# First sum of v on the PE, two-tensor small steps on the VectorE, and gate values laid out tile by tile

**Profile.** One profiled execution on the slowest core, in us unless ns is written; L12 is line 12 of the kernel. 1 busy time (PEld: TensorE's weight loads), 2 busy tenths in 40 slices (PEclk: granted clock), 3 DMA queues, 4 the chain that ended last, 5 costly groups with the idle time before them and its releaser, 6 DMA issues.

```text
span 759.2 us, 15799 instructions
## 1 busy us (share of the span) xinstructions
PE 701.4 (92%) x4903; PEld 567.1 (75%) x4904; DVE 490.5 (65%) x960; ACT 342.2 (45%) x564; POOL 195.2 (26%) x263
## 2 busy tenths in 40 slices
PE   4778898799999999999999888999999999999993
PEld 2556666677887788887778676788888888888882
DVE  8889996796689887889888768213436314645110
ACT  4455766543446262646444330124446425555221
POOL 5767874101112112121211001011222221222111
PEclk9987999999999999999999999899999999999997
DMA  9773437787147545447544404314445614651100
GB/s 312 264 252 96 131 86 231 270 314 298 41 154 228 184 133 171 149 155 234 180 152 152 139 15 156 122 44 152 149 152 185 209 41 153 204 203 39 43 28 17
DMA packets 47016, 118.44 MB, mean 156 GB/s; under 512 B 6079, under 2 KB 6079, under 8 KB 46528
## 3 DMA queue, kind: packets, MB, share of 16 engines
q1 hardware_dynamic: 35984, 88.49, 34.9%
q0 software_dynamic: 7200, 22.55, 8.6%
q10 hardware_dynamic: 3792, 6.87, 2.4%
HBM read 100.84 MB, written 18.09 MB: 157 GB/s over the span
## 4 chain that ended last, share of the span: by engine, by line
PE 61%; DVE 19%; issue 9%; ACT 3%; DVEq 2%; POOL 2%; DMA 1%; ACTq 0%; POOLq 0%
PE psum L1243 16%; PE psum L1215 14%; PE psum L1221 8%; PE psum L1248 8%; DVE w_lo L808 4%; PE psum L1230 3%; DVE psum L966 3%; PE psum L1201 2%; PE psum L1144 1%; DVE l_now L966 1%; DMA staged<-in_moe_w 1%; DVE hid_lo L955 1%; PE psum L1064 1%; DVE x_lo L949 1%; PE psum L1178 1%
## 5 line engine op out<-in xcount | busy, mean ns | idle before, releaser
L808 DVE TENSOR_TENSOR w_lo<-staged,w_hi 128x1024 f32 (+1 forms) x128 | 148.1, 1219 | 25.8 <-issue 23.2
L1243 PE MATMUL psum<-w_hi,hid_hi 128*128 128x512 f32 x352 | 141.7, 402 | 4.5 <-ACT hid_hi L651 2.9
L955 DVE TENSOR_TENSOR hid_lo<-psum,hid_hi 128x1024 fp32r<-128x1024 f32 x44 | 53.7, 1220 | 140.6 <-ACT hid_hi L651 140.6
L1215 PE MATMUL psum<-w_hi,x_hi 128*128 128x512 f32 x352 | 142.5, 405 | 1.9 <-ACT x_hi L630 1.6
L1215 PE MATMUL psum<-w_lo,x_hi 128*128 128x512 f32 x352 | 139.9, 398 | 0.0
L1243 PE MATMUL psum<-w_lo,hid_hi 128*128 128x512 f32 x352 | 137.9, 392 | 0.0
L601 ACT ACTIVATE w_hi<-staged 128x1024 f32 (+1 forms) x128 | 125.5, 1049 | 8.2 <-DMA staged<-in_moe_w 5.7
L624 ACT ACTIVATE y_sb<-psum,gate_list 128x512 f32<-128x512 f32 x44 | 30.3, 690 | 201.4 <-PE psum L1248 198.3
L966 DVE CUSTOM_DVE_ANT_0 psum<-y_sb,wg 128x512 f32<-128x512 f32 x168 | 109.8, 724 | 0.0
L1221 PE MATMUL psum<-w_hi,x_lo 128*128 128x512 f32 x352 | 90.0, 398 | 3.4 <-DVE x_lo L949 3.4
L644 ACT ACTIVATE hid<-psum 128x1024 f32<-128x1024 f32 x44 | 45.2, 1028 | 102.0 <-PE psum L1221 101.3
(11 more groups left out here) (189 smaller groups left out, 879.8 us busy)
## 6 DMA issues: line engine op xcount, KB each, us to landing
staged<-in_moe_w SPq DMA_DIRECT2D x128, 512.0 KB, 5.4
y_rows<-y_sb POOLq DMA_DIRECT2D x22, 256.0 KB, 4.7
v_win<-in_v_windows SPq DMA_DIRECT2D x20, 256.0 KB, 2.8
kT<-in_k_cols SPq DMA_DIRECT2D x16, 296.0 KB, 6.7
qT<-in_q_cols SPq DMA_DIRECT2D x16, 288.0 KB, 7.5
x_rows<-x_out ACTq DMA_DIRECT2D x18, 256.0 KB, 3.4
staged<-in_v_alone SPq DMA_DIRECT2D x4, 640.0 KB, 5.5
staged<-in_v_both SPq DMA_DIRECT2D x4, 512.0 KB, 6.7
```

The costliest lines, as they stand in the source:

```text
L808: w.tensor_tensor(w_lo[:, at], staged[:, c * PIECE:(c + 1) * PIECE], w_hi[:, at].bitcast(F32), ALU.subtract).then_inc(lo_done[half], 1)
L955: w.tensor_tensor(lo, psum[:, 2:4, :], hi.bitcast(F32), ALU.subtract).then_inc(hT_lo, 1)
L1215: m.matmul(psum[:, c, :], x_hi[:, i, :], wt[:, o:o + 512], start=(i == 0 and wt is w_hi), stop=False)
L1243: m.matmul(psum[:, 5, :], hid_hi[:, i, :], wt[:, o:o + DM], start=(i == 0 and wt is w_hi), stop=False)
```

**Timings so far.**

| | before |
|---|---|
| time, median of 3 runs | 763.08 us |
| the profiled execution | 760.9 us |
| its span | 759.2 us |
| PE busy | 701.4 us (92%) |
| VectorE (DVE) busy | 490.5 us (65%) |
| ScalarE (ACT) busy | 342.2 us (45%) |
| GpSimd (POOL) busy | 195.2 us (26%) |
| chain that ended last | PE 61%, DVE 19%, issue 9%, ACT 3% |
| mean granted clock of the PE | 0.972 of full speed |

**Reference program.**

```python
def _attn_ref(q, k, v):
    ...
    q_d = q.reshape(B, H, Sd, factor, D).mean(axis=3)
    k_d = k.reshape(B, H, Sd, factor, D).mean(axis=3)
    v_d = v.reshape(B, H, Sd, factor, D).mean(axis=3)
    out_d = sm_attn(q_d, k_d, v_d)
    out_up = np.repeat(out_d, factor, axis=2)
    mask = np.abs(pos[:, None] - pos[None, :]) < factor
    ...
    return (out_up + out_local).astype(np.float32)

def _moe_ref(x, w_gate, w_output_gate, w1, w2):
    logits = x @ w_gate
    e_idx = np.argmax(logits, axis=1)
    ...
    for e in range(E):
        mask = e_idx == e
        h = np.maximum(x[mask] @ w1[e], 0.0)
        ye = h @ w2[e]
        out[mask] = gate_w[mask, None] * eom[mask, e, None] * ye
    return out
# the second layer is the same without eom; x passes from one to the next
```

**Patch.** The first batch's v is summed on the PE by products with the identity that add up in PSUM, and the VectorE copies the sums out. The three copies that build the mask are made by ScalarE, and the mask's edges are set in slot 2. The VectorE's scaling of the pooled maxima and its addition of a small constant to the pooled sums take a second tensor instead of a constant. The gate and token values of both routings lie in a buffer of their own, tile by tile, with the columns of one tile side by side; ScalarE copies the chosen places into it. On the PE the second tile's transposes come ahead of the gate lists. In layer 1 the low parts of the next weights are made after the second tile's steps instead of before them. Two scratch buffers share the room of a third. The hunks left out hold the new semaphores and constants (`minus_scale` and `eps` are filled on the VectorE) and names.

```diff
 W1_SIZE, W2_SIZE = KD * F, KF * DM
 SLOT = W1_SIZE + W2_SIZE
 CHUNKS = -(-N // P)
-PAIR, TAKEN, GATE, TOKEN = 0, 2, 3, 6
+PAIR, CHOSEN = 0, 2
+TAKEN, GATE, TOKEN = 0, 1, 4
 STATIC, ROWS = 4, 2
 PACK = 32
 PIECES = 8
...
@@ -196,17 +199,18 @@
             return routing.enter_context(nc.sbuf_tensor(name, shape, dt))
 
         row_hot = sb_routing("row_hot", [P, NTILE, P], BF16)
-        values = sb_routing("values", [P, 8, NCOL, NTILE], BF16)
+        late_values = sb_routing("late_values", [P, NTILE, 6, NCOL], BF16)
+        values = sb_routing("values", [P, 3, NCOL, NTILE], BF16)
         gate_b = sb_routing("gate_b", [P, 3, NTILE], BF16)
         gate_rest = sb_routing("gate_rest", [P, NTILE])
         r_a = sb_routing("r_a", [P, E * NTILE])
-        bef = sb_routing("bef", [P, E * NTILE])
+        bef = sb_routing("bef", [P, E * NCOL])
         expd = sb_routing("expd", [P, E * NTILE])
-        z_all = sb_routing("z_all", [P, E * NTILE])
+        z_all = bef
         onehot = sb_routing("onehot", [P, E * NTILE])
         so_far = sb_routing("so_far", [P, E * NTILE])
         place = sb_routing("place", [P, NTILE, E + 1])
-        e_cmp = sb_routing("e_cmp", [P, NCOL, E])
+        e_cmp = bef[:, :].rearrange("p (n e) -> p n e", e=E)
         routing.close()
 
         wg2 = sb("wg2", [P, E, DM])
...
@@ -424,7 +432,7 @@
 
             def sum_v(b, step):
 
-                done = 5 * b - 3 if b else 0
+                done = 5 * (b - 1)
                 total = v_sum_alone[:, b % 2, :]
                 if step == 0:
                     pool.wait_ge(v4_in, 32 * b + 32)
@@ -459,7 +467,8 @@
                 if order.unit(k - 1):
                     normalise(k - 1)
                 for b, step, _ in order.v_steps[k]:
-                    sum_v(b, step)
+                    if b:
+                        sum_v(b, step)
 
             for layer in range(2):
                 (src_ready, gathered, x_in_tr, _, _, _, _, _, _, _, _, y_ev, y_stored, _) = in_layer[layer]
...
@@ -531,6 +540,14 @@
             act.dma_start(wg1[:, :, 0:2 * E], w_gates1.rearrange("(k p) e -> p k e", p=P)).then_inc(wg_in, 16)
             act.dma_start(wg2_cols[:, :, :], w_gate2.rearrange("(k p) e -> p k e", p=P)).then_inc(wg_in, 16)
 
+            act.wait_ge(band_done, 2)
+            a.activation(mask[KS:, 0, 0:KS], mask_hi[KS:, :], ACT.Copy).then_inc(mask_copied, 1)
+            act.wait_ge(mask_copied, 1)
+            a.activation(mask[:, 0, KS:], mask[:, 0, 0:KS], ACT.Copy).then_inc(mask_copied, 1)
+            act.wait_ge(mask_copied, 2)
+            a.activation(mask[:, 1:3, :], mask[:, 0, :].unsqueeze(1).to_broadcast([P, 2, 2 * KS]),
+                         ACT.Copy).then_inc(mask_copied, 1)
+
             def probs_out(k):
                 act.wait_ge(bank_full, k + 1)
                 if k >= 2:
@@ -608,6 +625,8 @@
                 if layer == 0:
                     split_high(0, 0, 0)
                     split_high(1, 0, 0)
+                act.wait_ge(tiles_chosen, layer + 1)
+                a.activation(late_column(TAKEN, T), values[:, CHOSEN, :, 0:T], ACT.Copy).then_inc(taken_copied, 1)
                 (_, gathered, x_in_tr, x_split, _, h_mm, h_ev, h_tr, hT_hi, _, y_mm, y_ev, y_stored, l_step) = in_layer[layer]
 
                 def y_out(j):
...
@@ -706,11 +728,13 @@
                 w.tensor_copy(from_row[:, :], from_row_i[:, :]).then_inc(tok_table, 1)
                 w.tensor_scalar(tile_end[:, :], iota_row[:, 0:NCOL], float(P), None, ALU.mult).then_inc(tok_table, 1)
                 restart_at_tiles(TOK_TILES)
-                dve.wait_ge(band_done, 2)
+                for s in range(2):
+                    for rows in range(2):
+                        w.memset(select[rows * KS:(rows + 1) * KS, s:s + 1], float(rows == s)).then_inc(selected, 1)
+
+            def mask_edges():
+                dve.wait_ge(mask_copied, 3)
                 lower, higher = slice(0, KS), slice(KS, P)
-                chain.link(w.tensor_copy(mask[higher, 0, 0:KS], mask_hi[higher, :]))
-                chain.link(w.tensor_copy(mask[:, 0, KS:], mask[:, 0, 0:KS]))
-                chain.link(w.tensor_copy(mask[:, 1:3, :], mask[:, 0, :].unsqueeze(1).to_broadcast([P, 2, 2 * KS])))
                 first, last = slice(0, BAND), slice(S + BAND - (SUBS * UNITS_A_BATCH - 1) * QS, KS)
                 for kind, rows, cols in ((1, lower, first), (2, higher, last)):
                     for r in range(2):
@@ -727,19 +751,15 @@
                                 qT[:, pair, b * S:(b + 1) * S].rearrange("p (j f) -> p j f", f=FACTOR),
                                 X_AXIS, ALU.add).then_inc(pooled, 1)
 
-            def sum_first_v():
-                dve.wait_ge(v4_in, 32)
+            def first_v_out():
                 dve.wait_ge(v_cleared, 1)
-                for f in (1, 2):
-                    chain.link(w.tensor_tensor(raw_both[:, 0, :], raw_both[:, 0, :], raw_both[:, f, :], ALU.add))
+                dve.wait_ge(v_first, 1)
+                w.tensor_copy(v_sum_alone[:, 0, :], psum[0:KEYS_ALONE, alone_bank, :]).then_inc(v_pooled, 1)
                 for s in range(2):
                     rows, cols = slice(s * KS, (s + 1) * KS), slice(s * D, (s + 1) * D)
-                    part = [raw_both[rows, f, :].rearrange("p (a d) -> p a d", a=HP) for f in (0, 3)]
-                    ins = w.tensor_tensor(v_sum_both[rows, 0, :, cols], part[0], part[1], ALU.add)
+                    ins = w.tensor_copy(v_sum_both[rows, 0, :, cols],
+                                        psum[rows, both_bank, 0:DM // 2].rearrange("p (a d) -> p a d", a=HP))
                 ins.then_inc(v_pooled, 1)
-                for s in range(2):
-                    for rows in range(2):
-                        w.memset(select[rows * KS:(rows + 1) * KS, s:s + 1], float(rows == s)).then_inc(selected, 1)
 
             def maxima(k):
 
@@ -749,7 +769,7 @@
                 if order.unit(k, "pooled"):
                     banks, top = pooled_scores(k), dmax[:, k % RING, :, :]
                     chain.link(w.tensor_reduce(top, banks.rearrange("p s c n -> p c s n"), X_AXIS, ALU.max))
-                    w.tensor_scalar(top, top, -SCALE / FACTOR ** 2, None, ALU.mult).then_inc(s_read, 1)
+                    w.tensor_tensor(top, top, minus_scale[:, :, :], ALU.mult).then_inc(s_read, 1)
                     return
                 i = order.units[k][1]
                 kind = {0: 1, UNITS_A_BATCH - 1: 2}.get(i % UNITS_A_BATCH, 0)
@@ -764,7 +784,7 @@
                 dve.wait_ge(s_exp, k + 1)
                 if order.unit(k, "pooled"):
                     total = dsum[:, k % RING, :, :]
-                    chain.link(w.tensor_scalar(total, total, EPS, None, ALU.add))
+                    chain.link(w.tensor_tensor(total, total, eps[:, :, :], ALU.add))
                 else:
                     total = row_sum[:, k % RING, :]
                     chain.link(w.tensor_reduce(total.rearrange("p (b r) -> p b r", r=2), by_head(prob[k % RING][:, :, :]),
@@ -781,7 +801,7 @@
                                 d_out[:, :, at // FACTOR:(at + n) // FACTOR].unsqueeze(3).to_broadcast(
                                     [P, HP, n // FACTOR, FACTOR]), ALU.add).then_inc(out_read, 1)
 
-            dve.wait_ge(consts, 2 * RING)
+            dve.wait_ge(consts, 2 * RING + 2)
             w.memset(wg1[:, :, 2 * E:], 0.0).then_inc(wg_padded, 1)
             tables()
             pool_pair(0, 0)
@@ -795,8 +815,10 @@
                     add_pooled(k - TURN - 1)
                 if order.unit(k + 2, "pooled"):
                     pool_pair(*order.units[k + 2][1:])
+                if k == 2:
+                    mask_edges()
                 if k == 3:
-                    sum_first_v()
+                    first_v_out()
 
             def split_low(half, n, slot):
 
...
@@ -859,6 +881,7 @@
                 chain.link(w.tensor_copy(pos_row[:, 0:T], pos_i[:, 2, 0:T]))
 
                 chain.link(w.tensor_tensor(chosen, tile_no[:, :, 0:T], over_columns(pos_tile[:, 0:T]), ALU.is_equal))
+                w.sem_inc(tiles_chosen, 1)
                 w.tensor_tensor(values[:, PAIR, :, 0:T], chosen, over_columns(from_tile[:, 0:T]),
                                 ALU.mult).then_inc(pairs_ready, 1)
                 w.tensor_scalar(values[:, PAIR + 1, :, 0:T], chosen, from_row[:, :], None,
@@ -881,9 +904,11 @@
 
                 def plan_tiles():
 
-                    chain.link(w.tensor_tensor(e_cmp[:, :, :], tile_end[:, :].unsqueeze(2).to_broadcast([P, NCOL, E]),
+                    if layer == 0:
+                        dve.wait_ge(z_ready, 1)
+                    chain.link(w.tensor_tensor(e_cmp, tile_end[:, :].unsqueeze(2).to_broadcast([P, NCOL, E]),
                                                end.unsqueeze(1).to_broadcast([P, NCOL, E]), ALU.is_ge))
-                    chain.link(w.tensor_reduce(e_of[:, 0, :], e_cmp[:, :, :], X_AXIS, ALU.add))
```

(49 more changed lines are left out.)

**Forecast.** Bounds: VectorE in attention (57 to 102 us), GpSimd's v sum around 22 us, PE in the mixture layers apart from routing. 1.9 - 1 + 5 + 2.8 - 0.9 = 7.8 us off 763.08 gives 755.3 us, range 750 to 760.

**Effect.** Slower: a run takes 2.7% more time than it did.

The changed kernel takes 783.35 us (median of 6 runs, 779.49 to 785.01) beside 762.93 us before: a ratio of 1.0266, interval 1.0244 to 1.0289. It is 20.4 us slower.

The account below looks back on a forecast made before the run.

Parts of the forecast that it names:

- The scattered writes: Routing: strided VectorE writes, 0.85 us for two, may become 1.6; about 2 us lost over five writes in layer 1.
- The gain that the layout was to bring: Routing of layer 1: 25 list products fall from 6.95 to 3 us, transposes (0.85 us) move ahead; net 2.8 us gained.
- What follows in layer 0: Routing of layer 0: the same writes come ahead of the low parts that release the next weights' transfer; 0.9 us lost.
- The first sum of v: Attention, PE instead of GpSimd: 7.5 us plus about 1.5 of copies, ending close to where it does now; 1 us lost.
- strongest way to a slower kernel: PE's v sum takes 12 us, holding scores back 4 to 5; freed waits become PE and ScalarE waits: 765.5 us; slower 0.07.
- The small steps with two tensors: VectorE, 32 small tensor_scalar steps: as two-tensor steps they no longer wait for GpSimd; 5 us counted as gained.
- The mask on ScalarE: Head: three mask copies leave the VectorE, first q and k landed by about 4.5 us; about 1.9 us gained.
- The later low parts of layer 1: Layer 1: moving the later low parts of the next weights costs nothing.

**Why the prediction was wrong.**

It forecast 755.3 us, 7.8 us faster; the kernel took 783.35 us, 20.4 us slower. The main cause is the new layout of the gate and token values: the VectorE now writes 2-byte values that aren't neighbours, and 650 of them take 3.16 us instead of 0.50. With the old layout put back alone the kernel took 768.68 us, 14.7 us less. The second cause is the first sum of v on the PE, about 4 to 7 us. With both undone it took 761.99 us beside 764.03 for the kernel before (ratio 0.999, 0.9966 to 1.0013).

**The scattered writes (the step that failed most).** The prediction saw them and put them on the path in both layers, but priced them at 0.8 us each, 2 us over the five of layer 1 and 0.9 over the three of layer 0. No row for a scattered 2-byte write stood behind that price. The trace before had scattered f32 writes beside dense steps of the same width (duration ns min/median/max; the smaller form is the minimum, the larger the maximum):

```profile
L829 DVE TENSOR_TENSOR r_a<-logits,r_col x2: 402/496/591, 135.6 to 444.4; 128x144 f32<-128x144 f32 x1, 128x200 f32<-128x200 f32 x1
L831 DVE SCALAR_TENSOR_TENSOR bef<-r_a,first_wins x2: 309/338/368, 136.0 to 445.0; 128x144 f32<-128x144 f32 x1, 128x200 f32<-128x200 f32 x1
```

At 200 values that is 1.1 ns a value more, an estimate of 0.7 us more for 650; the writes took 2.7 us more. The trace after shows 14.2 us instead of 2.2 in layer 1 and 6.3 instead of 1.1 in layer 0, so 12.0 and 5.2 us lost. With the VectorE's and ScalarE's loops turned on the same layout, so that the writes lie side by side and the reads 50 bytes apart, a step took 1.26 us and the kernel 771.22 us; with the writes 52 instead of 312 bytes apart a step took 3.23 us and the kernel 782.16 us. So it is the writes, and the distance makes no difference between these two. The Trainium skill, SBUF — State Buffer, section Door 1: The DMA port swizzle, says that SBUF has 16-byte lines and that each access that crosses to a new one pays a penalty. The near-equal times at 52 and 312 bytes agree; here writes 52 bytes apart cost far more than reads 50 bytes apart (3.23 against 1.26 us).

**The gain that the layout was to bring.** The 25 products that list the gates and tokens of layer 1 were forecast at 3 us and took 3.43 instead of 6.95; the transposes, 0.85 us, did move ahead. This step held. It saved 4.4 us in a place where the writes lost 12.0: the routing of layer 1 lost 7.6, where a gain of 2.8 was forecast.

**What follows in layer 0.** The prediction passed the writes' delay on to the next weights one to one, 0.9 us. The writes' 5.2 us came out larger: the next expert's weights landed 12.99 instead of 10.09 us after their buffer was free, and after a pause of 5.2 us instead of 0.4 the PE ran its next transposes at a granted clock of 0.50 and the products behind them at 0.81, both at 1.00 before, which cost 1.6 us. The filler products, which only keep the PE busy ahead of the first tile, had cost 1.2 us more (7.31 instead of 6.16 us, mean granted clock 0.61 instead of 0.72); they come before the writes, and with the writes 52 bytes apart they took 5.80 us, so the layout doesn't explain them. With the old layout alone the transposes and products were back at 1.09 and 3.86 us and the landing at 10.13 us. But with both parts undone they took 1.72 and 4.70 us and the landing 12.2 us, at the total of the kernel before. So how much the landing and the clock add to the writes' own 5.2 us isn't settled.

**The first sum of v.** It was forecast at 7.5 us plus 1.5 of copies, ending close to where GpSimd's ended, at a cost of 1 us. It took 10.27 us on the chain, from 14.95 to 25.21: 3.34 ns for each of 3,072 f32 columns (four of 512 and four of 256), inside the price range of 5.3 to 12 us that the prediction gave, and about twice the 1.74 ns of its fast row (144 columns in 0.25 us). The price was too low, and the forecast counted only when the sum would end; that the scores behind it wait it kept for its way to a slower kernel. The scores behind it in the PE's program waited, so the VectorE stood idle for 9.8 us, and the first masked scores came at 26.79 instead of 21.77 us. 3.9 us of that were left at the end of attention in the traces. Work was moved from an engine that could run beside the others to the one whose order the others follow. With the old sum put back alone the kernel took 779.41 us, 3.9 us less, with intervals that just overlap; on the old layout, putting it back too took the kernel from 768.68 to 761.99 us, with intervals that lie apart. The prediction's strongest way to a slower kernel had this mechanism, and at 765.5 us it left out the writes.

**The small steps with two tensors (failed).** 5 us were to be gained, because the mask addition, also a two-tensor step, never waits for GpSimd. But that step has one input in PSUM. With both in SBUF the small steps wait all the same: one started 0.06 us after a GpSimd addition and ended with it, 1.23 us later, where an undisturbed one takes 0.16. On the kernel before alone the edit gave 762.71 us beside 762.81. The Trainium skill, SBUF — State Buffer, SBUF: two separate sides, says so: a VectorE step with two SBUF inputs and a GpSimd step that reads SBUF exclude each other. The trace agrees.

**The mask on ScalarE (right in kind, too large).** 1.9 us were to be gained on the belief that the first q and k had landed by 4.5 us. The first q landed at 5.0 us, and the first pooling began at 5.06 instead of 6.46 us, 1.4 us earlier; the second waited for the second q, landed at 6.64 us, and began 1.1 us earlier. In the changed kernel the wait for the sum of v came behind it and outweighed the gain. With the layout and the sum undone and the mask left on ScalarE, the PE's first product with the sum of v began at 21.63 instead of 22.55 us: 0.9 us were left there, too little to show in that kernel's time.

**The later low parts of layer 1.** Forecast as free; the run with layout and sum undone kept this order and was not slower.

**What to carry to other kernels.**

When a layout is turned for the reader, price the writer by a row of the same width and the same step: here PE reads became 3.5 us cheaper and 2-byte writes that are not neighbours 12 us dearer on the same path, and turning the writer's loops alone took back 12 us of 20. Before an engine is relieved of a task, look at what it would wait for next: part of the mask's copies only hid transfers, and GpSimd's sum only became a longer one on the engine that all the others follow. A wait for another engine doesn't go away because the instruction has another name: look where the operands of the undisturbed sister lie. Here the step with one input in PSUM took 0.68 us beside a GpSimd addition, and the small steps with all inputs in SBUF waited in both forms.

**What was not expected of the hardware.**

- 2-byte writes of the VectorE that are not side by side take 3.16 us for 650 values at 312 bytes apart and 3.23 us at 52 (4.9 and 5.0 ns each), against 0.50 us side by side; ScalarE takes 3.05 us against 0.75 for such a copy. 200 scattered f32 values took 0.59 us, against 0.37 for a dense step of that width. Whether the width of the value makes the difference wasn't isolated.
- The PE ran the products of the sum of v without a pause from 14.7 us: 1.06 us for one pass of 512 f32 columns, started every 0.85 us, the same for all eight such passes. Of equal groups of 32 small products right behind them, the first took 1.13 us and the second 0.69:

```profile
25.13 1.13 PE L1089 MATMUL psum<-kT,qT 64*64 64x64 f32 x32
...
27.72 0.69 PE L1089 MATMUL psum<-kT,qT 64*64 64x64 f32 x32
```

  So the pace rose only between them, and the steady pace before it was, by this, the slow one. The granted clock reads 1.00 in all of these stretches (14 to 36 us), so up to there only the pace of equal products shows the level. From 42 us on it reads 0.50, and eight score products take 1.24 us instead of the 0.71 they took at 35.50 us.
